# A fused mLSTM and two-layer feed-forward kernel: chunk 0's exponents and weighted sum in another form, and the later gates computed behind tiles 0 and 1

## The diff under test

- Queues: q and k of chunk 0 go through SP's queue behind the first gates and the output gate; the gates of the later steps (`gates_row`) go through ACT's queue. `load_w1(1)` and `load_w1(2)` stand earlier.
- Exponents of chunk 0: the 16 products that spread the summed decay are replaced by four, with `a_of_head`, a 128x512 tile that DVE writes. They stand behind the four products of `w_row0`.
- Weighted sum of chunk 0: the weights are the stationary operand and the result has steps on partitions (`weighted_sum0`), so it is neither copied nor transposed.
- Gates of the later chunks: in two parts, at places 0 and 2, with intermediate values in a PSUM bank; some of the work goes to ACT. The turn of the gates goes from place 0 to 6, and the first update of the state from place 5 to 10.
- `w1_high(t.n + 3)` stands right behind `copy_product`, where `w1_high(t.n + 4)` stood at the end of a tile. POOL makes `w1_low(0)` to `w1_low(5)` ahead of `k_decayed(0)`, where it made three.
- Some waits on `yt_ready` become waits on `y_ready`.

```diff
...
@@ -59,8 +59,10 @@
 START = {1: 13, 2: 24, 3: 35, 4: 50, 5: 60}
 STEP_AT = (0, 1, 2, 3, 4, 5, 6, 8)
-GATES_AT = 0
-UPDATE0_AT = 5
+GATES_PARTS_AT = (0, 2)
+GATES_AT = 6
+UPDATE0_AT = 10
 QUARTERS0 = (0, 2, 1, 3)
...
@@ -366,15 +371,16 @@
             def load_a(c):
                 if c >= 2:
-                    sp.wait_ge(yt_ready, 2 * (c - 1))
+                    sp.wait_ge(y_ready, 2 * (c - 1))
                 sp.dma_start(wexp[:, c % 2], a_scratch[c - 1:c].to_broadcast([P, BH, L])).then_inc(abc_in[c % 2], 16)
             def load_e(c):
-                sp.wait_ge(yt_ready, 2 * c)
-                for b in range(B):
-                    sp.dma_start(qdec[half(b)],
-                                 e_scratch[c - 1:c, H * b:H * (b + 1)].to_broadcast([D, H, L])).then_inc(eab_in, 16)
+                sp.wait_ge(y_ready, 2 * c)
+                for b, rows in enumerate((HALF, D)):
+                    sp.dma_start(qdec[half(b, rows)],
+                                 e_scratch[c - 1:c, H * b:H * (b + 1)].to_broadcast([rows, H, L])).then_inc(eab_in, 16)
             def load_v(c):
                 sp.dma_start(tok[:, BH * D:TOKW], tok_d[c, :, BH * D:TOKW]).then_inc(v_in, 16)
...
@@ -393,20 +399,20 @@
                 sp.dma_start(ogate[:], o_d[:, c]).then_inc(o_in, 16)
             sp.dma_start(gates0[:], gates0_d).then_inc(gates0_in, 16)
-            sp.dma_start(gates_row[0:BH], gates_d.rearrange("g c h t -> h g c t")).then_inc(gates_in, 16)
             sp.dma_start(ogate[:], o_d[:, 0]).then_inc(o_in, 16)
+            load_qk(0)
             load_w1(0)
             load_v(0)
+            load_w1(1)
+            load_w1(2)
             sp.dma_start(gates_ch[0:LBH].rearrange("p (g t) -> p g t", t=L),
                          gates_d.rearrange("g c h t -> (c h) g t")).then_inc(gates_ch_in, 16)
-            load_w1(1)
             load_k(0)
             sp.wait_ge(pre, 1)
             for c in range(LATER):
                 first = (c + 1) * L - 1
                 sp.dma_start(m_ch[c * BH:(c + 1) * BH, 0:L + 1], m_run[0:BH, first:first + L + 1]).then_inc(m_in, 16)
-            load_w1(2)
             load_w1(3)
             load_qk(1)
             load_w1(4)
...
@@ -496,19 +501,14 @@
                 nc.gpsimd.tensor_tensor(low, w2_raw(j), high.bitcast(F32), ALU.subtract).then_inc(w_ready, 1)
-            pool.wait_ge(pre0, 6)
-            nc.gpsimd.memset(qdec[32:HALF], 0.0).then_inc(gaps_cleared, 1)
-            pool.wait_ge(gaps_cleared, 1)
+            pool.wait_ge(pre, 1)
             pool.wait_ge(raw_in[0], 16)
             nc.gpsimd.tensor_scalar(w1_part(0, 0, 0, W1H), w1_raw(0, W1H), 1.0, 1.0, ALU.mult,
                                     ALU.mult).then_inc(w_high, 1)
-            w1_low(0)
-            w1_low(1)
-            pool.wait_ge(pre, 7)
-            w1_low(2)
+            for j in range(6):
+                w1_low(j)
             k_decayed(0)
-            for j in range(3, 9):
+            for j in range(6, 9):
                 w1_low(j)
             for c in START:
                 if c < NCH - 1:
...
@@ -576,15 +575,29 @@
                 hs = quarter(n)
                 nc.scalar.activation(wexp[:, 0, hs], banks[:, hs.start // HU, :].rearrange("p (h t) -> p h t", t=L),
                                      ACT.Exp).then_inc(exp_done, 1)
-            yt_copy(0, 0)
-            yt_copy(0, 1)
+            nc.scalar.activation(wst0[0:BH], w_row0[0:BH], ACT.Identity,
+                                 bias=a_cum0[0:BH, L - 1:L]).then_inc(pre0, 1)
             w1_high(1)
-            for b in range(B):
-                x0_high(0, slice(b * L, (b + 1) * L), 2 * b)
+            x0_high(0, slice(0, L), 0)
             w1_high(2)
-            act.wait_ge(pre, 4)
-            nc.scalar.activation(ea[0:LBH], a_cum[0:LBH], ACT.Exp).then_inc(ea_done, 1)
-            w1_high(3)
+            x0_high(0, slice(L, CT), 2)
+            def gates(part):
+                if part == 0:
+                    act.wait_ge(m_in, 16 * LATER)
+                    act.wait_ge(xs_ready, 2)
+                    nc.scalar.activation(banks[0:LBH, GATES, 0:L + 1], m_ch[0:LBH, 0:L + 1],
+                                         ACT.Identity).then_inc(m_copied, 1)
+                    return
+                act.wait_ge(pre, 4)
+                nc.scalar.activation(ea[0:LBH], a_cum[0:LBH], ACT.Exp).then_inc(ea_done, 1)
+                act.wait_ge(sel_done, 3)
+                nc.scalar.activation(half_sel[:], half_sum[:].unsqueeze(2).to_broadcast([LBH, B, HALF]),
+                                     ACT.Identity).then_inc(sel_done, 1)
+                act.wait_ge(ea_done, 1)
+                nc.scalar.activation(ea_last[:], head_sel[:], ACT.Identity,
+                                     scale=ea[0:LBH, L - 1:L]).then_inc(sel_done, 1)
             def state_weights():
                 act.wait_ge(per_step_ready, 1)
...
@@ -647,6 +662,8 @@
             for t in [Tile(n) for n in range(TILES)]:
                 copy_product(t)
+                if t.n + 3 < NT1:
+                    w1_high(t.n + 3)
                 hidden_high(t)
                 if t.layer == 0:
                     attention(2 * t.n)
...
@@ -654,8 +671,6 @@
                     behind_output(Tile(t.n - LAG))
                 if t.layer == 0:
                     attention(2 * t.n + 1)
-                if t.n + 4 < NT1:
-                    w1_high(t.n + 4)
             copy_outputs(N2 - 1)
         @block.vector
...
@@ -679,7 +694,7 @@
                     nc.vector.tensor_copy(dst, up_tile()).then_inc(c_ready, 1)
                     return
                 if c >= 2:
-                    dve.wait_ge(yt_ready, 2 * c)
+                    dve.wait_ge(y_ready, 2 * c)
...
@@ -744,54 +759,50 @@
             nc.vector.tensor_tensor(i0, i0, m_run[:, 0:L], ALU.subtract).then_inc(pre0, 1)
             dve.wait_ge(pre0, 5)
             nc.vector.tensor_tensor(w_row0[:], i0, a_cum0[:], ALU.subtract).then_inc(pre0, 1)
+            dve.wait_ge(consts_r, 6)
+            nc.vector.tensor_tensor(a_of_head[:].rearrange("p (h t) -> p h t", t=L),
+                                    a_cum0[:].unsqueeze(1).to_broadcast([P, HU, L]),
+                                    head_of[:].unsqueeze(2).to_broadcast([P, HU, L]), ALU.mult).then_inc(a_spread, 1)
             rows = gates_row[0:BH].rearrange("p (g t) -> p g t", g=2)
             dve.wait_ge(gates_in, 16)
             nc.vector.tensor_tensor_scan(m_run[0:BH, L:S], rows[:, 0], rows[:, 1], m_run[0:BH, L - 1:L], ALU.add,
                                          ALU.max).then_inc(pre, 1)
-            dve.wait_ge(pre0, 6)
-            nc.vector.tensor_tensor(wst0[:], w_row0[:], a_cum0[:, L - 1:L].to_broadcast([P, L]),
-                                    ALU.add).then_inc(pre0, 1)
-            by_row = ident[0:LBH, 0:LBH].rearrange("p (c b h) -> p c b h", b=B, h=H)
-            nc.vector.tensor_reduce(out=half_sums[:], in_=by_row, axis=mybir.AxisListType.X,
-                                    op=ALU.add).then_inc(sel_done, 1)
             for b in range(B):
                 for j in range(2):
                     probs(0, j, b)
             x0_half(0, 0)
             x0_half(0, 1)
-            nc.vector.tensor_reduce(out=head_sel[:], in_=by_row.rearrange("p c b h -> p c h b"),
-                                    axis=mybir.AxisListType.X, op=ALU.add).then_inc(sel_done, 1)
-            dve.wait_ge(sel_done, 1)
-            nc.vector.tensor_reduce(out=half_sum[:], in_=half_sums[:].rearrange("p c b -> p b c"),
-                                    axis=mybir.AxisListType.X, op=ALU.add).then_inc(sel_done, 1)
-            dve.wait_ge(sel_done, 3)
-            nc.vector.tensor_copy(half_sel[:], half_sum[:].unsqueeze(2).to_broadcast([LBH, B, HALF])).then_inc(sel_done, 1)
             for b in range(B):
                 x0_low(0, slice(b * L, (b + 1) * L), 2 * b)
-            f, i = gates_ch[0:LBH, 0:L], gates_ch[0:LBH, L:2 * L]
-            dec, cum, row = a_dec[0:LBH], a_cum[0:LBH], w_row[0:LBH]
-            dve.wait_ge(m_in, 16 * LATER)
-            dve.wait_ge(gates_ch_in, 16)
-            nc.vector.tensor_tensor(dec, f, m_ch[0:LBH, 0:L], ALU.add).then_inc(pre, 1)
-            dve.wait_ge(pre, 2)
-            nc.vector.tensor_tensor(dec, dec, m_ch[0:LBH, 1:L + 1], ALU.subtract).then_inc(pre, 1)
-            dve.wait_ge(pre, 3)
-            nc.vector.tensor_tensor_scan(cum, ones[0:LBH], dec, 0.0, ALU.mult, ALU.add).then_inc(pre, 1)
-            nc.vector.tensor_tensor(i, i, m_ch[0:LBH, 1:L + 1], ALU.subtract).then_inc(pre, 1)
-            dve.wait_ge(pre, 5)
-            nc.vector.tensor_tensor(row, i, cum, ALU.subtract).then_inc(pre, 1)
-            dve.wait_ge(pre, 6)
-            nc.vector.tensor_tensor(wst[0:LBH], row, cum[:, L - 1:L].to_broadcast([LBH, L]), ALU.add).then_inc(pre, 1)
-            dve.wait_ge(ea_done, 1)
-            dve.wait_ge(sel_done, 4)
```

(97 more changed lines are left out.)

## The program it belongs to

```
for t in range(S):
    m_new = maximum(f[t] + m, i[t])
    f_stab = exp(f[t] + m - m_new);  i_stab = exp(i[t] - m_new);  m = m_new
    C = f_stab * C + i_stab * outer(v[t], k[t])
    n = f_stab * n + i_stab * k[t]
    y[t] = sigmoid(o[t]) * (C @ q[t]) / maximum(abs(n . q[t]), 1)
x = y laid out as (B * S, H * D)             # (1536, 320)
x = ((x @ w_a) * (x @ w_b)) @ w_out          # w_a, w_b 320 x 1536; w_out 1536 x 320
h = x @ w_in                                 # 320 x 2048
out = maximum(0.01 * h, h) @ w_out2          # 2048 x 320
```

## Baseline

| | |
|---|---|
| time, median of 3 runs | 443.51 us (443.38 to 443.53) |
| time of the profiled execution | 443.48 us |
| its span | 441.8 us |
| granted clock of TensorE, mean | 1.0 |
| PE busy | 431.6 us (98%) |
| DVE, ACT, POOL busy | 199.1, 171.9, 106.5 us |
| share of PE in the chain that ended last | 96% |

### One profiled run, no edit

One profiled execution on the slowest core, in us unless ns is written; L12 is line 12 of the kernel. 1 busy time (PEld: TensorE's weight loads), 2 busy tenths in 40 slices (PEclk: granted clock), 3 DMA queues, 4 the chain that ended last, 5 costly groups with the idle time before them and its releaser, 6 DMA issues.

```text
span 441.8 us, 7473 instructions
## 1 busy us (share of the span) xinstructions
PE 431.6 (98%) x2981; PEld 380.9 (86%) x2981; DVE 199.1 (45%) x355; ACT 171.9 (39%) x349; POOL 106.5 (24%) x88
## 2 busy tenths in 40 slices
PE   6889999999999999999999999999999999999997
PEld 4879999999987888888888888999999999999996
DVE  4652485847357445533322226433344333433342
ACT  3466846272463252223222225333333333333332
POOL 3369945150130030029544440000000000000000
PEclk9999999999999999999999999999999999999999
DMA  8869361443400300042122200000010000010001
GB/s 294 334 237 362 145 237 76 180 135 136 176 1 1 119 3 1 1 152 78 56 70 71 67 33 0 1 0 1 1 61 0 1 0 1 1 60 0 1 1 61
DMA packets 11224, 34.89 MB, mean 79 GB/s; under 512 B 1269, under 2 KB 3493, under 8 KB 9781
## 3 DMA queue, kind: packets, MB, share of 16 engines
q1 hardware_dynamic: 11044, 33.35, 21.1%
q10 hardware_dynamic: 144, 1.05, 0.6%
HBM read 32.31 MB, written 2.05 MB: 78 GB/s over the span
## 4 chain that ended last, share of the span: by engine, by line
PE 96%; DVE 1%; DMA 1%; ACT 1%; issue 0%; DVEq 0%; ACTq 0%
PE banks L1030 50%; PE banks L1068 19%; PE banks L1054 16%; PE banks L894 3%; PE banks L932 3%; PE banks L922 1%; DMA gate_rows<-gates 1%; PE banks L940 1%; PE banks L950 1%; PE banks L908 1%; PE banks L958 1%; ACT w_slots L569 0%; PE banks L973 0%; PE banks L980 0%; DVE weights L672 0%
## 5 line engine op out<-in xcount | busy, mean ns | idle before, releaser
L1030 PE MATMUL banks<-x_parts,w_slots 128*128 128x512 f32 (+1 forms) x984 | 197.1, 350 | 1.7 <-ACT a_copy L598 1.7
L1030 PEld LDWEIGHTS banks<-x_parts,w_slots 128*128 128x128 f32 x984 | 158.8, 189 | 25.1 <-issue 2.2
L598 ACT ACTIVATE a_copy<-banks 128x512 f32<-128x512 f32 (+1 forms) x96 | 52.1, 542 | 132.1 <-PE banks L1030 131.9
L605 ACT ACTIVATE hidden_high<-banks 128x512 fp32r<-128x512 f32 (+1 forms) x96 | 52.3, 545 | 106.3 <-DVE banks L809 66.5
L818 DVE TENSOR_TENSOR hidden_low<-banks,hidden_high 128x512 fp32r<-128x512 f32 (+1 forms) x96 | 60.0, 625 | 58.7 <-ACT hidden_high L605 56.4
L809 DVE TENSOR_TENSOR banks<-banks,a_copy 128x256 f32<-128x256 f32 (+1 forms) x48 | 27.1, 565 | 90.2 <-PE banks L1030 75.5
L811 DVE SCALAR_TENSOR_TENSOR banks<-banks,a_copy 128x512 f32<-128x512 f32 x48 | 33.6, 700 | 69.8 <-ACT a_copy L598 69.8
L1054 PE MATMUL banks<-hidden_high,w_slots 128*128 128x256 f32 (+1 forms) x240 | 64.8, 344 | 0.0
L1068 PE MATMUL banks<-w_slots,hidden_high 128*128 128x320 f32 x216 | 47.8, 308 | 0.0
L1054 PE MATMUL banks<-hidden_low,w_slots 128*128 128x256 f32 (+1 forms) x144 | 47.4, 336 | 0.0
L1054 PEld LDWEIGHTS banks<-hidden_high,w_slots 128*128 128x128 f32 x240 | 41.3, 190 | 5.6 <-issue 0.6
(11 more groups left out here) (108 smaller groups left out, 343.6 us busy)
## 6 DMA issues: line engine op xcount, KB each, us to landing
w_raw<-w SPq DMA_DIRECT2D x12, 576.0 KB, 7.5
qk_buf<-qk SPq DMA_DIRECT2D x5, 1024.0 KB, 6.5
weights<-a_scratch SPq DMA_DIRECT2D x5, 1024.0 KB, 7.0
w_raw<-w SPq DMA_DIRECT2D x9, 352.0 KB, 2.8
w_raw_extra<-w SPq DMA_DIRECT2D x7, 352.0 KB, 5.4
tok_buf<-tok SPq DMA_DIRECT2D x6, 336.0 KB, 4.7
o_gate<-og SPq DMA_DIRECT2D x6, 320.0 KB, 3.4
tok_buf<-tok SPq DMA_DIRECT2D x6, 320.0 KB, 3.9
```

Source lines behind the costliest of these rows:

```text
L598: act.activation(acp[:, 0:t.size], banks[:, t.bank if t.layer else 0, 0:t.size], ACT.Identity).then_inc(copy_done, 1)
L605: act.activation(hh[:, t.n % 3, 0:t.size], banks[:, t.bank, 0:t.size], ACT.Identity).then_inc(high_done, 1)
L1030: ins = nc.tensor.matmul(banks[:, bank, 0:t.size], w, xs[:, xi, t.cols], start=(n == 0), stop=(n == len(terms) - 1))
```

## Timing with the edit

New time over old: 1.0141, so slower.

| | before | changed |
|---|---|---|
| median | 443.44 us (442.50 to 443.53, 4 runs) | 449.44 us (449.22 to 450.05, 4 runs) |
| span of the profiled execution | 441.8 us | 447.8 us |
| mean granted clock of TensorE in it | 1.0 | 0.987 |
| PE busy | 431.6 us | 433.6 us |

The changed kernel is slower by 6.0 us, ratio 1.0141 (1.0125 to 1.0157). The forecast was 443.3 us, with a range up to 445.5.

A forecast was written before the change was run, and what follows sets the result against it. PE, at 98%, was taken to set the end, so only work before about 50 us could pay. 5 us won, nearly 5 lost in one new wait, 0.2 us left: 443.3 us, range 441.5 to 445.5.

The forecast's parts named there:

- this wait and its path: Before tile 7: update(0), chunk 1's tokens, w1(8), then ACT's conversion, hidden_high(5), exponents, a_copy(6); nearly 5 us lost.
- most of the gain is given back: After tile 5: 5 us won, nearly 5 lost in one new wait, 0.2 us left.
- The update's end: update(0), moved behind tile 5's input products, was to end near 35.9 us, where it ended at 33.1.
- tile 0 was put at 18.9: Chunk 0's part: tile 0 was to start near 18.9 us instead of 21.85.
- The removed copies and transposes: Between chunk 0's weighted sum and x0: 0.61 us for the copy, 1.3 us in all with the transposes.
- The landing of w1(8): In SP's queue behind chunk 1's tokens: w1(8) was to come at 41.5 us, against 39.68 before.
- With an emptier queue I take 5.6: From the update to w1(8)'s arrival in SP's queue: 5.6 us assumed, against 6.6 before.
- the first gates: At the kernel's start: 4.57 us to arrive beside q and k; leaving alone, an estimated 1.8 us less.
- tiles 0 to 2 run without a wait between them: Gates and weight conversions no longer stand between tiles 0, 1 and 2, giving some 2 us more.
- The strongest way to the other side: First gates arrive no sooner, w1(8) again takes 6.6 us, tile 7 starts at 48: kernel 446.0 us.

## Looking back

### Why the prediction was wrong

The main cause of the measured 6.0 us is one new wait. The first update of the state was moved from place 5 to place 10. SP's queue holds the tokens of chunk 1 until that update is done, and the weights w1(8) to w1(11) stand behind the tokens. ACT works in order and has the conversion of w1(8) in front of hidden_high(5), so it stood for 7.4 us, and PE for 6.55 us in front of tile 7. With those four transfers issued ahead of the tokens, and nothing else changed, the kernel took 443.63 us instead of 449.44. With the late update alone, in the kernel before, it took 452.35 us.

The prediction had this wait and its path. The step that failed is its size: it let w1(8) land at 41.5 us and tile 7 start at 45.7, at the full clock. w1(8) landed at 46.0, tile 7 started at 50.27, and it ran at half the clock. Point by point:

- **The mechanism was forecast.** The prediction said that most of the gain is given back in this wait, and named its members one after the other. The chain of waits shows just these, and from the landing of w1(8) to the start of tile 7 it took 4.2 us as forecast (46.0 to 50.27).
- **The update's end was mis-sized by 2.7 us.** 35.9 was forecast, 38.6 measured. Nearly all of it comes from chunk 0's part: tile 0 was put at 18.9 and started at 21.33. By the forecast's terms the weighted sum starts at 13.2; it started sooner, at 12.41, though PE waited 1.29 us for q and k, which the forecast did not have. The loss is behind that: from the start of the sum to tile 0 the forecast leaves 5.7 us, and it took 8.9. Some 1.5 us of this are the form. The removed copies and transposes were credited with 1.3 us and the sum was given the time of the old, but it took 3.74 us against 2.27. With the four transfers ahead and the clock at 1.0 the stretch is 7.2 us long with the new form (14.12 to 21.33) and 7.1 with the old (12.51 to 19.59), so the form wins nothing. The other 1.7 us went with the clock, which fell to 0.59 and 0.56 from 16 to 20 us, where the profile of the kernel before had 1.0.
- **The landing of w1(8) was mis-sized by 1.8 us.** "With an emptier queue I take 5.6" after the update; it was 7.4, more than the 6.6 of before. It was 7.3 as well with the late update alone and in the changed kernel with the old sum, so an emptier queue at that point did not make it faster. From its issue w1(8) took 6.5 us, before the change 4.4, with the same transfers right behind it both times (1 MB of exponents, three more blocks of weights, q and k of chunk 2). What came behind therefore doesn't explain the difference. The trace's packets show where the time went: the 128 packets of w1(8) began from 36.98 to 39.04 us before, and from 41.79 to 45.49 after, the last 22 of them behind 43.5, when packets of the exponents were already on their way. Why these came late stays open.
- **The clock in tile 7 was left out.** After 6.55 us without work PE's clock was at 1.2 GHz, and the tile took 3.75 us instead of 2.18: 1.6 us.
- **Sum of the misses:** 2.7 + 1.8 + 1.6 = 6.1 us, against 449.44 - 443.3 = 6.1. Of these some 3.3 us are the clock, 1.7 in chunk 0's part and 1.6 in tile 7.
- **What held:** the first gates were used at 3.92 us instead of 5.38, about 1.5 us sooner where 1.8 was estimated, and tiles 0 to 2 run without a wait between them. Tile 3 starts 3.75 us sooner than before. With the four transfers ahead and the old sum the kernel took 441.74 us, 1.4 us less than the 443.16 of before on the same chip: this much the rest of the change is worth.
- **The strongest way to the other side** had the gates no sooner and w1(8) 6.6 us after the update, and was priced at 446.0 us. Its terms give 48.5 for tile 7 and not the 48 it says, so 446.2. The side was the right one; it, too, left out the clock and the slower sum. The range ended at 445.5, below even this, and was too narrow.

What stays open: why the clock falls in some executions of the new sum and not in others. With PE kept busy ahead of it the mean was 1.0 in 8 of 10 runs instead of 2 of 10, so the idle stretches seem to have a part in it; that two still fell says that they may not be all. The old sum behind the same stretches (1.1 and 0.95 us in its profile) kept the clock in 5 of 5 runs, so the form has a part too. And of the profiles with the new sum, the one with the least idle time ahead of it (0.47 and 0.95 us, with w1(8) alone ahead) had the clock at 0.50 longest. How the slower sum would fare with fillers that fit the gaps wasn't tried, nor q and k ahead of the output gate in SP's queue, which would shorten the new wait for them.

### What to carry to other kernels

When a step moves to a later place, look for everything that waits for it, and then for what stands behind those waits in an in-order queue: here a transfer that had nothing to do with the step cost 6 us, and reordering the queue gave 5.8 of them back. A wait of PE of several us is to be priced with the work behind it at half the clock, here 1.6 us on top of 4.5. When operands of a product are swapped, time both forms: fewer moving columns (42 for 128) came with 117 ns for an instruction instead of 71.

### What the hardware showed

- A product with 128 stationary and 42 moving float32 columns took 114 ns for each of its two instructions at the full clock (3.66 us / 32), its counterpart with 42 stationary and 128 moving 71 ns. Products of 64 rows with 128 stationary and 128 moving columns, in alternating halves, took 64 ns.
- With PE busy by the profile (2.00 of 2.00 us) the granted clock stood at 0.50 from 16 to 22 us, in and behind the new sum, in the profiled run with the four transfers ahead. The busy share in a profile does not tell the clock.
- A transfer of 576 KB, issued with nothing but 656 KB of tokens in front of it, took 6.5, 6.4 and 6.4 us in three kernels, and 4.4 us in the kernel before, where the queue had been busy all along.
- The Trainium skill, DMA: Bandwidth & Descriptors, section "Queues, rings and completion order", says that completion in one issuing queue is not first in, first out. The trace of the changed kernel agrees: three of the small transfers of m_by_chunk, issued from 8.04 us on, had landed by 15.0, ahead of the gates of the later chunks, issued at 4.09 in the same queue, which landed at 15.25.
